# Row of inverse sums turned on VectorE and spread through DRAM, first MLP chunk split on GpSimd

### Which function is being tuned?

```python
# 4 x 8 = 32 heads, 576 positions, head size 64; f gives a decay per head and position
scores = scale * np.matmul(q, k.transpose(0, 1, 3, 2))
cum = np.cumsum(np.log(np.clip(f, 0.0001, 1.0)), axis=-1)
scores = np.where(causal, -1e9, scores + cum[:, :, :, None] - cum[:, :, None, :])
attn = np.exp(scores - np.max(scores, axis=-1, keepdims=True))
attn = attn / (np.sum(attn, axis=-1, keepdims=True) + 1e-09)   # the inverse sums meant here
x = np.matmul(attn, v)                                         # -> 2304 tokens x 512
h = x @ w_in                                                   # 512 -> 2048, the first MLP
x = np.maximum(0.01 * h, h) @ w_out                            # 2048 -> 512
h = x @ w2_in                                                  # 512 -> 1024, the second MLP
solu = h * softmax(h)
x = layer_norm(solu) * g_ln @ w2_out                           # 1024 -> 512
```

### What was edited?

The inverse sums of a pair are written into a 128x32 tile, VectorE turns it in blocks of 32x32, four DMAs write it to a scratch array in DRAM, and two DMAs read the row back, each to 64 partitions (`put_rinv`, `get_rinv`). `normalise` takes the row from SBUF and moves to the end of step 7. ScalarE's spread and TensorE's turning are gone, and with them the waits that guarded the PSUM banks that held the row. GpSimd splits chunk 0 of the first MLP in the last pair, between its two splits of v. TensorE makes `hidden` block 0 in the last step of the last pair, block 1 among the last products with v, and runs three blocks ahead of `project` in chunk 0 (one ahead before). The last `normalise` moves into chunk 0, after its third block.

```diff
@@ -59,6 +59,7 @@
     cum_dram = nc.dram_tensor("cum_scratch", [HEADS, S], F32, kind="Internal").ap()
+    rinv_dram = nc.dram_tensor("rinv_scratch", [16, P], F32, kind="Internal").ap()
     y_dram = [nc.dram_tensor(f"y_scratch{p}", [P, FF2], F32, kind="Internal").ap() for p in range(2)]
     base = -(-nc.sbuf_base // 64) * 64
...
@@ -126,12 +128,16 @@
         pth = [place("pth0", [P, QB, S], F32R, a), place("pth1", [P, QB, S], F32R, [win_at[0] + 2048 * pt_late])]
         ptl = [place("ptl0", [P, QB, S], F32R, a), place("ptl1", [P, QB, S], F32R, [winl_at[0] + 2048 * pt_late])]
         o_low = place("o_low", [D, S], F32, a)
-        o_pair = place("o_pair", [P, S], F32, a)
+        pair_at = [xs_end]
+        o_pair = place("o_pair", [P, S], F32, pair_at)
+        rinv_rows = place("rinv_rows", [P, S], F32, pair_at)
         negmax = place("negmax", [P, 16], F32, a)
         sums = [place(f"sums{p}", [P, 8, 2], F32, a) for p in range(2)]
         sums_e = place("sums_e", [P, 2, 8], F32, a)
-        rinv = place("rinv", [P, 2, 8], F32, a)
-        rinv_wide = place("rinv_wide", [P, QB, 2, D], F32, a)
+        rinv = place("rinv", [P, 32], F32, pair_at)
+        rinv_t = place("rinv_t", [P, 32], F32, pair_at)
+        assert pair_at[0] <= xs_top
+        rinv_by_head = rinv[:, 0:16].rearrange("p (h i) -> p h i", h=2)[:, :, 0:QB]
         assert a[0] <= top[0]
         table_load = place("table_load", [P, 1], F32, a)
         assert a[0] <= top[0]
...
@@ -278,12 +286,7 @@
             return 256 if k == 1 else 0
-        row_bank, row_column = score_bank(0), P
-        assert score_bank(1) == row_bank + 1 and row_column + S <= 512 + score_column(1)
-        rinv_rows = bank[:, row_bank:row_bank + 2, :].rearrange("p a b -> p (a b)")[:, row_column:row_column + S]
         FIRST_COLS = ((0, 2 * P), (2 * P, S))
...
@@ -366,20 +369,40 @@
             load_v(0, 1, True)
             load_qk(1, 0, False)
+            def put_rinv(hp):
+                sp.wait_ge(rinv_turned, hp + 1)
+                if not (isinstance(hp, int) and hp == 0):
+                    sp.wait_ge(rinv_in, 32 * hp)
+                for a_ in range(QUADS):
+                    sp.dma_start(rinv_dram[:, 32 * a_:32 * a_ + 32], rinv_t[32 * a_:32 * a_ + 16, :]).then_inc(rinv_out, 16)
+            def get_rinv(hp):
+                sp.wait_ge(rinv_out, 16 * QUADS * hp + 16 * QUADS)
+                if not (isinstance(hp, int) and hp == 0):
+                    sp.wait_ge(x_done, hp)
+                for hh in range(2):
+                    row = rinv_dram[8 * hh:8 * hh + QB, :].rearrange("i q -> (i q)").unsqueeze(0)[:, 0:S]
+                    sp.dma_start(rinv_rows[D * hh:D * hh + D, :], row.to_broadcast([D, S])).then_inc(rinv_in, 16)
             def pair(hp):
                 known = isinstance(hp, int)
                 for hh in range(2):
                     if not (known and 2 * hp + hh + 3 >= HEADS):
                         load_qk(hp + 1 + hh, 1 - hh, False)
-                    if not (known and hp == PAIRS - 1):
-                        load_v(hp + 1, hh, False)
-                        load_decay(hp + 1, hh, False)
+                    if hh == 0 and not (known and hp == 0):
+                        put_rinv(hp - 1)
+                    load_v(hp + 1, hh, False)
+                    load_decay(hp + 1, hh, False)
+                    if hh == 0 and not (known and hp == 0):
+                        get_rinv(hp - 1)
             pair(0)
             with sp.Fori(1, PAIRS - 2) as hp:
                 pair(hp)
             pair(PAIRS - 2)
+            put_rinv(PAIRS - 2)
+            get_rinv(PAIRS - 2)
             def load_win(n):
                 p = n % 2
@@ -394,10 +417,14 @@
                 sp.dma_start(wout_raw[n % 2][:], w_out[P * n:P * n + P, :]).then_inc(wout_dma[n % 2], 16)
             WIN_AHEAD = 4
-            for n in range(WIN_AHEAD + 2):
+            for n in range(WIN_AHEAD):
                 load_win(n)
                 if n < 2:
                     load_wout(n)
+            put_rinv(PAIRS - 1)
+            get_rinv(PAIRS - 1)
+            for n in range(WIN_AHEAD, WIN_AHEAD + 2):
+                load_win(n)
             for n in range(2, NF):
                 load_wout(n)
                 if n + WIN_AHEAD < NF:
@@ -495,10 +522,22 @@
                 nc.gpsimd.tensor_tensor(v_hl[hh][:, :, D:2 * D], v_raw[hh][:], f32(v_hl[hh][:, :, 0:D]), ALU.subtract
                                         ).then_inc(v_lo, 1)
+            def first_chunk():
+                pool.wait_ge(x_done, PPB)
+                for k in range(KD):
+                    nc.gpsimd.tensor_scalar(xh[0][:, k, :], xT[:, k, 0:CH], 1.0, 1.0, ALU.mult, ALU.mult).then_inc(xs_hi, 1)
+                for k in range(KD):
+                    pool.wait_ge(xs_hi, k + 1)
+                    nc.gpsimd.tensor_tensor(xl[0][:, k, :], xT[:, k, 0:CH], f32(xh[0][:, k, :]), ALU.subtract
+                                            ).then_inc(xs_lo, 1)
             def pair(hp):
                 known = isinstance(hp, int)
                 for hh in range(2):
                     split_v(hp, hh, known and hp == 0)
+                    if known and hp == PAIRS - 1 and hh == 0:
+                        first_chunk()
                     if not (known and hp == PAIRS - 1):
                         split_qk(hp + 1, hh, False)
@@ -603,19 +642,9 @@
                 nc.scalar.activation(xh[p][:, k, :], xT[:, k, bass.ds(cn * CH, CH)], ACT.Copy).then_inc(xs_hi, 1)
-            def spread_rinv(hp):
-                act.wait_ge(rinv_done, hp + 1)
-                if not (isinstance(hp, int) and hp == 0):
-                    act.wait_ge(rinv_row, hp)
-                nc.scalar.activation(rinv_wide[:], rinv[:, :, 0:QB].rearrange("p h i -> p i h").unsqueeze(3).to_broadcast(
-                    [P, QB, 2, D]), ACT.Copy).then_inc(rinv_spread, 1)
             def pair(hp, first, last):
                 for k in range(STEPS):
                     upper(hp, k, first)
-                    if k == 4 and not first:
-                        spread_rinv(hp - 1)
                     if k == 0 and not first:
                         copy_low(hp - 1, 0, 1)
                     if k == 2 and not first:
@@ -628,8 +657,6 @@
                         exp(hp, k + AHEAD)
                     elif not last:
                         exp(hp + 1, k + AHEAD - STEPS)
-                    if last and k >= STEPS - KD:
-                        chunk_hi(0, 0, k - STEPS + KD)
             act.wait_ge(consts, 5)
             act.wait_ge(dve_consts, 5)
@@ -638,14 +665,10 @@
             pair(0, True, False)
             with act.Fori(1, PAIRS - 1) as hp:
                 pair(hp, False, False)
-            act.wait_ge(x_done, PPB)
             pair(PAIRS - 1, False, True)
-            spread_rinv(PAIRS - 1)
             copy_low(PAIRS - 1, 0, 1)
             copy_low(PAIRS - 1, 1, 0)
             copy_low(PAIRS - 1, 1, 1)
-            act.wait_ge(x_done, PAIRS)
             def slope(cn, n, first):
                 s = NF * cn + n
@@ -671,6 +694,8 @@
                     slope(cn, n, first)
                     if n == 0 and not first:
                         store_act(cn - 1)
+                    if first and n == 4:
+                        act.wait_ge(x_done, PAIRS)
                     if 4 <= n < 4 + KD and not last:
                         chunk_hi(cn + 1, 1 - p, n - 4)
                     if last and 8 <= n < 10:
...
@@ -829,15 +855,21 @@
             def reciprocal(hp):
                 dve.wait_ge(sum_done, 2 * hp + 2)
+                if isinstance(hp, int) and hp == 0:
+                    dve.wait_ge(rinv_init, 1)
+                else:
+                    dve.wait_ge(rinv_turned, hp)
+                nc.vector.reciprocal(rinv_by_head, sums_e[:, :, 0:QB]).then_inc(rinv_done, 1)
+                dve.wait_ge(rinv_done, hp + 1)
                 if not (isinstance(hp, int) and hp == 0):
-                    dve.wait_ge(rinv_spread, hp)
-                nc.vector.reciprocal(rinv[:, :, 0:QB], sums_e[:, :, 0:QB]).then_inc(rinv_done, 1)
+                    dve.wait_ge(rinv_out, 16 * QUADS * hp)
+                nc.vector.transpose(rinv_t[:], rinv[:]).then_inc(rinv_turned, 1)
             def normalise(hp, pair_offset):
-                dve.wait_ge(rinv_row, hp + 1)
+                dve.wait_ge(rinv_in, 32 * hp + 32)
                 dve.wait_ge(o_done, 4 * hp + 4)
-                nc.vector.tensor_tensor(xflat[:, bass.ds(pair_offset, S)], rinv_rows, o_pair[:], ALU.mult
+                nc.vector.tensor_tensor(xflat[:, bass.ds(pair_offset, S)], rinv_rows[:], o_pair[:], ALU.mult
                                         ).then_inc(x_done, 1)
             def offset(hp):
@@ -862,15 +894,11 @@
                         combine(hp - 1, 1, 0)
                     if k == 6 and not first:
                         combine(hp - 1, 1, 1)
-                    if k == 7 and not first:
-                        if not last:
```

(77 more changed lines are left out.)

### What did one profiled run look like?

One profiled execution on the slowest core, in us unless ns is written; L12 is line 12 of the kernel. 1 busy time (PEld: TensorE's weight loads), 2 busy tenths in 40 slices (PEclk: granted clock), 3 DMA queues, 4 the chain that ended last, 5 costly groups with the idle time before them and its releaser, 6 DMA issues.

```text
span 836.1 us, 15280 instructions
## 1 busy us (share of the span) xinstructions
PE 820.7 (98%) x4796; PEld 750.6 (90%) x4796; DVE 539.2 (64%) x1227; ACT 384.2 (46%) x873; POOL 259.7 (31%) x272
## 2 busy tenths in 40 slices
PE   6999999999999999999999999999999999999998
PEld 4888888888799999999999999999998888888886
DVE  6788888988888644344334334434445888888872
ACT  6898999999911111111111111111115556666643
POOL 5887878787665100000000000000354311111100
PEclk9999999999989999999999999999999999999999
DMA  7656566565344300000000000000040333333431
GB/s 172 155 152 165 148 156 152 152 155 149 90 116 130 90 26 1 1 1 1 1 1 1 1 1 1 1 0 1 28 149 26 123 116 128 133 136 125 136 139 51
DMA packets 57354, 69.19 MB, mean 83 GB/s; under 512 B 23456, under 2 KB 40480, under 8 KB 57312
## 3 DMA queue, kind: packets, MB, share of 16 engines
q1 hardware_dynamic: 57312, 68.62, 29.0%
HBM read 54.89 MB, written 13.71 MB: 82 GB/s over the span
## 4 chain that ended last, share of the span: by engine, by line
PE 94%; ACT 1%; POOL 1%; DMA 1%; issue 1%; DVE 1%; SPq 0%; ACTq 0%; POOLq 0%; DVEq 0%
PE bank L1132 24%; PE bank L1148 16%; PE bank L1184 10%; PE bank L1152 8%; PE bank L1073 8%; PE bank L1206 8%; PE bank L1038 6%; PE bank L1025 4%; PE bank L1021 4%; PE bank L1209 4%; PE bank L1049 1%; PE bank L1024 1%; DMA qk_raw<-in_qkT 1%; POOL w2outl L543 1%; DMA cum_scratch<-gate_cum 0%
## 5 line engine op out<-in xcount | busy, mean ns | idle before, releaser
L655 ACT ACTIVATE slope_h<-bank 128x384 f32<-128x384 f32 x96 | 47.3, 493 | 327.1 <-PE bank L1132 327.1
L900 DVE TENSOR_TENSOR g<-bank,slope_h 128x384 f32<-128x384 f32 x96 | 53.5, 557 | 202.8 <-ACT slope_h L655 202.8
L1132 PE MATMUL bank<-xh,winh 128*128 128x384 f32 x384 | 128.8, 335 | 0.0
L1132 PE MATMUL bank<-xh,winl 128*128 128x384 f32 x384 | 128.6, 335 | 0.0
L1132 PE MATMUL bank<-xl,winh 128*128 128x384 f32 x384 | 128.6, 335 | 0.0
L1148 PE MATMUL bank<-gh,woutl 128*128 128x384 f32 x384 | 128.3, 334 | 0.0
L1148 PE MATMUL bank<-gh,wouth 128*128 128x384 f32 x384 | 128.3, 334 | 0.0
L517 POOL TENSOR_SCALAR w2inh<-win_raw 128x512 fp32r<-128x512 f32 x8 | 5.6, 703 | 320.8 <-PE bank L1132 319.0
L581 ACT ACTIVATE sc<-sc,negmax 128x128 f32<-128x128 f32 (+4 forms) x160 | 96.2, 601 | 11.1 <-DVE negmax L799 9.9
L799 DVE CUSTOM_DVE_ANT_0 sc<-bank,dec 128x128 f32<-128x128 f32 (+4 forms) x160 | 86.2, 538 | 19.1 <-PE bank L1038 10.9
L805 DVE TENSOR_TENSOR ptl<-bank,pth 128x128 fp32r<-128x128 f32 (+4 forms) x160 | 76.9, 481 | 10.0 <-ACT pth L590 9.0
(11 more groups left out here) (109 smaller groups left out, 1758.2 us busy)
## 6 DMA issues: line engine op xcount, KB each, us to landing
qk_raw<-in_qkT SPq DMA_DIRECT2D x64, 288.0 KB, 4.3
dec<-cum_scratch SPq DMA_DIRECT2D x31, 288.0 KB, 3.3
y_scratch<-yq SPq DMA_DIRECT2D x17, 512.0 KB, 2.6
yT<-y_scratch SPq DMA_DIRECT2D x68, 128.0 KB, 2.8
win_raw<-in_w_in SPq DMA_DIRECT2D x24, 256.0 KB, 3.0
wout_raw<-in_w_out SPq DMA_DIRECT2D x18, 256.0 KB, 2.7
out_x<-o_t SPq DMA_DIRECT2D x18, 256.0 KB, 2.9
v_raw<-in_v SPq DMA_DIRECT2D x32, 128.0 KB, 3.0
```

The lines of the kernel that those rows point to most:

```text
L1132: last = mm(o, w[:, n, k, :], x[:, k, :], start=(m == 0), stop=(m == len(passes) - 1))
```

### How long did it take before?

| | before |
|---|---|
| time, median of 3 runs | 837.13 us |
| time of the profiled execution | 837.94 us |
| span of its trace | 836.1 us |
| TensorE busy (matmul) | 820.7 us, 98% of the span |
| VectorE busy | 539.2 us, 64% |
| ScalarE busy | 384.2 us, 46% |
| GpSimd busy | 259.7 us, 31% |
| mean granted TensorE clock | 0.994 of full speed |
| DMA | 69.19 MB |

### What did the forecast say?

TensorE was taken to bound attention; 10.5 us from 15 pairs plus 3 us where attention ends made 13.5 us, so 837.1 - 13.5 = 823.6 us, 8 times in 10 between 818 and 831 us.

### Faster or slower?

New time over old: 1.0169, so slower.

The kernel after took 851.0 us (median of 4 runs, 849.97 to 852.68), the one before 837.16 us: a ratio of 1.0169, 95% interval 1.0156 to 1.0183. It is slower by 13.8 us, where 13.5 us less was forecast, and lies outside the range given.

The account below looks back on a forecast made before the run.

Parts of the forecast that it names:

- 0.70 us in each of 15 pairs: In each attention pair: removing TensorE's five turning matmuls (0.65 us) and the score matmul's hold-up saves 0.70 us, 10.5 us in all.
- 3 us at the end of attention: Where attention ends: hidden blocks 0 and 1 put into TensorE's gaps give back 3 us, not all of the idle time.
- near 12.1 us: VectorE's work in an attention pair: it gains a small block transpose and stays near 12.1 us, against 12.0 before.
- What shortens TensorE's work in a pair therefore shortens the pair: Attention pairs: TensorE, busy 13.42 of 13.50 us, sets the pair's length until VectorE becomes the limit.
- The way it would end slower: At normalise in every pair: row late behind queued loads, VectorE and TensorE wait; 15 us cost, 852 us; slower: 0.07.

### Why was the prediction wrong?

The forecast was 823.6 us, 13.5 us faster; the kernel took 851.0 us, 13.8 us slower than the 837.16 us of before.

**The step that failed.** The forecast added up what TensorE would save, 0.70 us in each of 15 pairs and 3 us at the end of attention. It took VectorE's work to stay "near 12.1 us" a pair, which is the kernel before's 12.0 us and a small block transpose. The move of the row from PSUM to SBUF was put at nothing, and so was the delay that the new work would put on VectorE's chain. Measured, VectorE was busy for 13.4 to 13.7 us in seven pairs, because normalise, once begun, stood still for GpSimd.

**The main cause.** The change moved the row of inverse sums from PSUM to SBUF, so that VectorE's normalise reads both inputs from SBUF, and it made normalise start within a tenth of a microsecond of GpSimd's subtraction for the low part of q, which reads SBUF as well. In that overlap the one that starts second stands still until the first is done. In the kernel after normalise came 0.06 us behind in the pair shown and took 1.97 us instead of 0.76; seven pairs had it so (the lost races, below). VectorE's step then comes 1.2 us late, and TensorE, which needs it, idles for 1.34 us of a pair of 14.76 us. In a pair of the same kernel in which normalise came first TensorE idles for 0.5 us, and the pair takes 13.56 us. In five of the seven pairs the mean granted clock fell as well, to 0.80 or 0.89, which made such a pair up to 16.9 us long. One added wait, which lets GpSimd begin that subtraction only after normalise, brought normalise back to 0.76 us in all pairs of the loop and the kernel from 851.0 to 834.87 us. These 16.1 us are more than the whole loss.

The Trainium skill has this, in SBUF — State Buffer: a VectorE instruction with two SBUF inputs contends with a GpSimd instruction that reads SBUF (section "Who interferes with whom"), and the second of them to issue is blocked until the first is done (section "Summary: rules for kernel authors"). The traces agree on both sides: 1.97 us for normalise where GpSimd was first, and 1.94 us instead of 1.42 for GpSimd where normalise was first. With the row in PSUM, as before, the same instructions overlapped and none grew.

**The price of the turning on TensorE.** The forecast put 0.70 us on a pair, from TensorE's five matmuls of 0.65 us. With the whole trip of the row left out, and a constant row instead, a pair fell from 13.50 to 13.11 us: 0.39 us, a little over half. TensorE's busy time did fall by 0.73 us, from 13.42 to 12.69, but its idle time rose from 0.08 to 0.42 us. "What shortens TensorE's work in a pair therefore shortens the pair" broke well before VectorE was full: it was busy for 11.94 of the 13.11 us. The engines hand each other one step after the other, and those hand-overs bound the pair before VectorE's busy share was at its top: of the chain of waits, which before ran through TensorE alone but for 0.7%, a quarter was then VectorE's steps and the starting of instructions.

**The price of the new work on VectorE.** The forecast saw only its busy time, "near 12.1 us" (12.17 were measured), and gave it no price. With normalise never held up, the pair with the trip took 13.55 us against 13.11 without: 0.44 us, the whole gain and a little more. VectorE's next scores came 0.96 instead of 0.47 us after the reciprocal, for a turn of 0.21 us. The turning alone made 0.20 us of it (13.31 us), the DMAs alone 0.09 (13.20 us). The other 0.15 us come only with both, and VectorE's next scores are later by as much: they came 0.81 us after the reciprocal with the turn and no DMAs.

**The way it would end slower.** The forecast named a row that comes back late, with VectorE waiting at normalise. VectorE did stand at normalise, but not for the row: it lands in time, and no wait for it shows. That the 852 us named there is so near the 851.0 measured is luck. What the queue delayed was a decay row, once, in pair 1, for 2.57 us; with the DMAs left out VectorE waited 0.2 us for it at most.

**The end of attention.** 3 us were expected from the new order there. From the reciprocal of the last pair to the end it was 605.9 us before (836.1 - 230.2) and 601.5 us after (850.9 - 249.4): 4.4 us, and 3.3 to 4.4 us in the traces of the other kernels with the new order. This step held. What each part of the new order gave was not tried apart.

**The whole difference.** Summed over the spans of the two profiled executions: the start 1.7 us shorter, 14 pairs 21.95 us longer, the rest 5.5 us shorter, together 14.8 us, the difference of 850.9 and 836.1. With GpSimd waiting, the 14 pairs took 192.7 us instead of 211.2, 18.5 us less. Of these, 15.6 us lie in the last twelve pairs, where all seven lost races are: they are the lost races and the clock behind them. Seven waits of 1.21 us (14.76 - 13.55) make 8.5 us of that, which leaves about 7 us to the clock, an estimate. The other 2.9 us lie in the first two pairs, where no race is lost: after the late decay row the clock was still 0.50 from 40 to 45 us in the kernel after, and 1.00 with GpSimd waiting. Why it came back earlier with GpSimd waiting stays open. What is left of the 21.95 us, 3.5 us, is the late decay row (2.8 us, in the first two pairs) and twelve pairs of 13.55 instead of 13.50 us.

### What carries over to other kernels?

When an operand of a VectorE instruction moves from PSUM to SBUF, look at what GpSimd does at that moment: there, a VectorE instruction with two SBUF inputs and a GpSimd instruction that reads SBUF, started within 0.1 us of each other, were a race. Where its loser had slack (GpSimd) the delay cost little; where it had none (VectorE) the whole of it went down the chain. Where one of the two has slack, a wait that makes it second is worth more than leaving the order to chance; here it was worth 16.1 us. Price a removed or added instruction by the chain between the engines, not by its busy time: where three engines were each busy for 88% or more of a stage, 0.73 us off one gave 0.39 us, and an instruction of 0.21 us on another, with its waits, delayed that engine by 0.49 us.

### What did the runs show of the hardware?

A start 0.06 us earlier on GpSimd made a VectorE instruction of 0.76 us into one of 1.97 us; a start 0.02 to 0.10 us later made GpSimd's 1.42 us into 1.94 to 2.01 us. With the DMAs but without the turning both starts fell together (119.83 us each in one pair), and the times of that one kernel ran from 830.46 to 840.76 us.

TensorE's granted clock stayed full in pairs with 0.3 to 0.5 us of idle time, and also in two running in which normalise lost the race, with 1.3 us each (69.5 to 99.1 us). In the next pair of that kind the mean over the pair fell to 0.89, and in each of the four later ones to 0.80 or 0.89, though a pair at full clock lay ahead of every one of them; at 0.80 a pair took 16.9 us instead of 14.8.
